# Linear attention with two dense layers: the state's products in quarters of the array, the output in two banks

**Trace summary.** One profiled execution on the slowest core, in us unless ns is written; L12 is line 12 of the kernel. 1 busy time (PEld: TensorE's weight loads), 2 busy tenths in 40 slices (PEclk: granted clock), 3 DMA queues, 4 the chain that ended last, 5 costly groups with the idle time before them and its releaser, 6 DMA issues.

```text
span 1358.1 us, 33187 instructions
## 1 busy us (share of the span) xinstructions
PE 1342.4 (99%) x12834; PEld 1243.5 (92%) x12834; DVE 851.9 (63%) x1362; ACT 738.1 (54%) x1502; POOL 966.2 (71%) x925
## 2 busy tenths in 40 slices
PE   7999999999999999999999999999999999999999
PEld 6898999999999999998999999999999999999998
DVE  8886656465664656245666666757675666666666
ACT  5655555464555545346555565555655555555552
POOL 6775645464555557388898989887987887877772
PEclk9999999999999999999999999999999999999999
DMA  9431312223131221002101010101030101011001
GB/s 331 128 113 57 113 57 92 78 74 96 57 112 58 92 71 44 13 13 70 37 24 47 24 47 23 47 23 46 24 116 24 47 25 46 24 35 34 23 12 70
DMA packets 42424, 83.72 MB, mean 62 GB/s; under 512 B 5824, under 2 KB 31168, under 8 KB 42304
## 3 DMA queue, kind: packets, MB, share of 16 engines
q1 hardware_dynamic: 42304, 82.01, 18.8%
HBM read 77.28 MB, written 4.72 MB: 60 GB/s over the span
## 4 chain that ended last, share of the span: by engine, by line
PE 93%; DVE 3%; issue 1%; ACT 1%; POOL 1%; DMA 1%; SPq 0%; DVEq 0%; ACTq 0%; POOLq 0%
PE PS L930 30%; PE PS L919 25%; PE PS L825 21%; PE PS L835 11%; PE PS L759 2%; PE PS L792 1%; PE PS L788 1%; DVE KQ L1259 1%; PE PS L771 1%; PE PS L776 0%; PE PS L806 0%; PE PS L801 0%; PE PS L763 0%; ACT QX L1029 0%; DMA KQ<-in_qka 0%
## 5 line engine op out<-in xcount | busy, mean ns | idle before, releaser
L1545 DVE SCALAR_TENSOR_TENSOR acc<-PS,prob,acc 128x384 f32<-128x384 f32 x360 | 221.6, 616 | 208.4 <-PE PS L930 208.4
L1029 ACT ACTIVATE QX<-KQ 48x256 f32<-48x256 f32 x288 | 120.9, 420 | 97.4 <-DVE KQ L1259 81.6
L1161 ACT ACTIVATE mixed<-PS 128x512 f32<-128x512 f32 x192 | 112.7, 589 | 89.8 <-PE PS L919 89.0
L1259 DVE TENSOR_TENSOR KQ<-KQ,TOT 112x512 f32<-112x512 f32 (+1 forms) x126 | 124.6, 1010 | 34.0 <-PE PS L771 18.1
L1386 DVE TENSOR_TENSOR hid<-PS,hid 128x384 f32<-128x384 f32 x96 | 53.2, 554 | 116.9 <-PE PS L825 104.3
L1189 ACT ACTIVATE mixed<-mixed 128x512 f32<-128x512 f32 x192 | 118.4, 617 | 0.0
L1629 POOL TENSOR_TENSOR hs1l<-hid,hs1h 128x384 fp32r<-128x384 f32 x48 | 56.9, 1186 | 69.8 <-ACT hs1h L1048 69.8
L1629 POOL TENSOR_TENSOR hs0l<-hid,hs0h 128x384 fp32r<-128x384 f32 x48 | 56.4, 1176 | 65.9 <-ACT hs0h L1048 65.9
L1188 ACT ACTIVATE H_1h<-mixed 128x512 fp32r<-128x512 f32 x32 | 20.3, 634 | 129.8 <-DVE mixed L1518 129.8
L1044 ACT ACTIVATE hid<-PS 128x384 f32<-128x384 f32 x96 | 47.2, 492 | 60.5 <-PE PS L825 55.7
L1596 POOL TENSOR_TENSOR row<-row 128x384 f32<-128x384 f32 x24 | 24.7, 1030 | 74.0 <-DMA V<-in_v 74.0
(11 more groups left out here) (536 smaller groups left out, 5002.8 us busy)
## 6 DMA issues: line engine op xcount, KB each, us to landing
row<-in_rows SPq DMA_DIRECT2D x24, 768.0 KB, 4.4
KQ<-in_qka SPq DMA_DIRECT2D x24, 672.0 KB, 4.8
rawA<-in_w SPq DMA_DIRECT2D x32, 384.0 KB, 3.0
rawB<-in_w SPq DMA_DIRECT2D x32, 384.0 KB, 3.2
V<-in_v SPq DMA_DIRECT2D x24, 384.0 KB, 4.9
out_y<-acc SPq DMA_DIRECT2D x24, 192.0 KB, 2.6
raw<-in_w_gate SPq DMA_DIRECT2D x3, 768.0 KB, 14.5
raw<-in_w_val SPq DMA_DIRECT2D x3, 768.0 KB, 12.4
```

What stands on the lines that cost most here:

```text
L1029: done = nc.scalar.activation(QX[p][rows, :, g, :].rearrange("d a (n t) -> d a n t", t=2 << level), right, ACT.Copy)
L1161: nc.scalar.activation(mixed[:, COPIED[g], :], PS[:, hidden_banks[HIDDEN[g]], :], ACT.Copy).then_inc(copied, 1)
L1259: dve.tensor_tensor(x, x, y, ALU.mult).then_inc(kq_ready[p], 1)
L1545: dve.scalar_tensor_tensor(out=to, in0=result, scalar=weight, in1=to, op0=ALU.mult, op1=ALU.add).then_inc(acc_ready, 1)
```

**Old kernel.**

- time, median of 3: 1359.85 us (1359.79 to 1360.36)
- profiled execution: 1359.95 us, span 1358.1 us
- PE busy: 1342.4 us, 99% of the span
- DVE, ACT, POOL busy: 63%, 54%, 71%
- chain that ended last, by engine: PE 93%, DVE 3%, others 1% or less

**Reference program.**

```python
def _attn_ref(q, k, v, alpha):
    B, H, S, D = q.shape
    state = np.zeros((B, H, D, D), dtype=np.float32)
    y = np.zeros_like(q)
    for t in range(S):
        state = alpha[:, :, t, :, None] * state + np.einsum('bhd,bhe->bhde', k[:, :, t], v[:, :, t])
        y[:, :, t] = np.einsum('bhd,bhde->bhe', q[:, :, t], state)
    return y

def reference(**kwargs):
    ...
    x = np.ascontiguousarray(attn_out.transpose(0, 2, 1, 3)).reshape(B * S, H * D)
    x = _moe_ref(x=x, **moe_kwargs)        # (sigmoid(x @ w_gate) * (x @ w_val)) @ w_out
    return _moe2_ref(x=x, **moe2_kwargs)   # sum over 4 experts of p_e * (relu(x @ w1[e]) @ w2[e])
```

**Patch.** For all but the first three steps the output task gets two adjacent PSUM banks, one for the even heads and one for the odd heads. The state's products come first, for all pairs, and each takes one head (48 rows of the partitions) and 64 of the 128 queries, against 48 columns of the state: a quarter of the array. The values' products follow, in 32-row strips as before, now alternating between the two banks. VectorE's sum of the output reads both banks. The list of tasks gets a second entry for the output and an empty one behind the state's update, so that the turn of banks closes again: 12 places to a step for 10.

```diff
@@ attention_slots @@
             if level == LEVELS:
-                tasks += [(TRK, j, 0), (YOUT, j, 0)]
+                tasks += [(TRK, j, 0), (YOUT, j, 0), (YOUT, j, 1)]
...
+    for slot in slots:
+        for j in range(STEPS_T):
+            if (STATE, j, 0) in slot:
+                slot.insert(slot.index((STATE, j, 0)) + 1, (NONE, j, 0))
     return slots
@@ in_use @@
-    return kind not in (TRK, STATE) or sc % CHUNKS < CHUNKS - 1
+    return kind != NONE and (kind not in (TRK, STATE) or sc % CHUNKS < CHUNKS - 1)
@@ attention_moe_program @@
+        def y_banks(base, j):
+            low, high = sorted(bank_of((YOUT, j, part), base) for part in range(2))
+            return PS[:, att_bank0 + low:att_bank0 + high + 1, 0:PAIRS * D].rearrange("s g (a d) -> s g a d", d=D)
@@ TensorE, task @@
-                before = before_in_bank(i, (kind, j, level), base)
-                if before:
-                    wait_count(pe, *kept(before[0], i, *before[1:]))
+                split = kind == YOUT and not is_first(i, sc)
+                for part in range(2) if split else (level,):
+                    before = before_in_bank(i, (kind, j, part), base)
+                    if before:
+                        wait_count(pe, *kept(before[0], i, *before[1:]))
...
-                    for a in range(PAIRS):
+                    for a in range(PAIRS) if not split else ():
                         for mine in sides if chunk else ():
                             pe.matmul(bank[mine, a * 2 * D:(a + 1) * 2 * D], KQ[p][0:R, 0, a, mine], state_of(i, sc - 1)[0:R, a, :],
                                       start=True, stop=False, skip_group_check=True)
...
+                    banks = y_banks(base, j) if split else None
+                    for a in range(PAIRS) if split and chunk else ():
+                        for g in range(2):
+                            mine = slice(HB * g, HB * g + D)
+                            for half in (slice(0, HC), slice(HC, C)):
+                                pe.matmul(banks[half, g, a], KQ[p][mine, 0, a, half], ST[mine, a, g * D:(g + 1) * D],
+                                          start=a == 0, stop=False, skip_group_check=True)
+                    for h in range(H) if split else ():
+                        for mine in sides:
+                            mm = pe.matmul(banks[mine, h % 2, h // 2], AT[p][:, h, mine], V[p][:, 0, h * D:(h + 1) * D],
+                                           start=not chunk, stop=True, skip_group_check=True)
                     mm.then_inc(y_done, 1)
@@ VectorE, task @@
-                    dve.tensor_tensor(ynat_of(i, sc)[:], bank[:, 0:DM], y_near[sc % 2][:], ALU.add).then_inc(y_ready, 1)
+                    if is_first(i, sc):
+                        dve.tensor_tensor(ynat_of(i, sc)[:], bank[:, 0:DM], y_near[sc % 2][:], ALU.add).then_inc(y_ready, 1)
+                    else:
+                        to, near_part_y = (t[:].rearrange("s (a g d) -> s a g d", g=2, d=D) for t in (ynat, y_near[sc % 2]))
+                        dve.tensor_tensor(to, y_banks(base, j), near_part_y, ALU.add).then_inc(y_ready, 1)
```

More of the change, by code:

```diff
@@ L80 @@
 UNBANKED = (PREP, SCALE, NEAR)
+NONE = "no product"
 AHEAD = 3
@@ L740, in task @@
                 p, chunk = buffer_of(i, sc), sc % CHUNKS
-                if kind in UNBANKED or not in_use(kind, sc) or not exists(i, sc):
+                if kind in UNBANKED or not in_use(kind, sc) or not exists(i, sc) or (kind, level) == (YOUT, 1):
                     return
                 bank = PS[:, att_bank0 + bank_of((kind, j, level), base), :]
-                before = before_in_bank(i, (kind, j, level), base)
-                if before:
-                    wait_count(pe, *kept(before[0], i, *before[1:]))
+                split = kind == YOUT and not is_first(i, sc)
[3 more added lines that the diff above has]
+                        wait_count(pe, *kept(before[0], i, *before[1:]))
                 if base == 0:
@@ L1354, in task @@
                         first_decays(sc, level)
-                elif kind == YOUT:
+                elif (kind, level) == (YOUT, 0):
                     wait_count(dve, trx_done, sc - 1 if is_first(i, sc) else per_step(i, sc, 1, 0))
@@ L1358, in task @@
                     dve.wait_ge(y_done, per_step(i, sc, 1, 1))
-                    dve.tensor_tensor(ynat_of(i, sc)[:], bank[:, 0:DM], y_near[sc % 2][:], ALU.add).then_inc(y_ready, 1)
+                    if is_first(i, sc):
+                        dve.tensor_tensor(ynat_of(i, sc)[:], bank[:, 0:DM], y_near[sc % 2][:], ALU.add).then_inc(y_ready, 1)
+                    else:
+                        to, near_part_y = (t[:].rearrange("s (a g d) -> s g a d", g=2, d=D) for t in (ynat, y_near[sc % 2]))
+                        dve.tensor_tensor(to, y_banks(base, j), near_part_y, ALU.add).then_inc(y_ready, 1)
                 elif kind == STATE:
```

**Forecast.** The prediction took TensorE to bound the kernel around the change. A gain of 3.8 us less 2.5 us of new waits gave 1.3 us off 1359.85: 1358.5 us, between 1354.8 and 1362.3.

**Outcome.** About level: a run takes 0.27% more time than it did.

The changed kernel takes 1363.24 us (median of 15 runs) against 1359.81 us for the kernel before in the same series: ratio 1.0027, 95% interval 1.0020 to 1.0034, so it is slower by 2.7 to 4.6 us.

What follows compares the result with a forecast made beforehand.

Steps and rivals of the forecast that it cites:

- TensorE sets the time: Around the change in the attention steps: TensorE busy 99% of the span, so each nanosecond saved or lost shows in the end.
- Quarter products take half the time of the strips: State products in a step: columns halved from 96 to 48, quarters overlapping four at a time, 0.68 us falls to 0.34.
- One more change of shape: Between quarters and strips in each step: one more change of the array's shape, 0.13 us, leaving 0.21 us saved a step.
- The forecast gain of 3.8 us: Attention steps: 18 of 24 gain 0.21 us each; three keep the old path, three begin a batch without state.
- The new wait: First step of seven tiles: scores wait for ScalarE's key copy; four lose 0.1 to 0.2 us, three 0.55 to 0.7.
- The strongest other side: State products: quarters of different rows don't overlap, state keeps 0.68 us, shape changes and waits add, 1364.6 us; slower had 0.20.

**Why the prediction was wrong.**

The forecast was 1358.5 us (1354.8 to 1362.3), most likely no change; the kernel is slower by 3.4 us. The main cause is the order of banks: with two of the three banks given to the output, the next level's scores take the bank of the transposed keys, and in the three steps that begin a batch TensorE stands still until ScalarE has copied these keys; this costs 0.71 us each time, 2.1 us in all. A pause in one dense group, which the new order has too and the kernel before has not, adds 0.94 us. The order of banks put into the kernel before, with no product changed, gave 1363.59 against 1359.72 us, the whole loss; the changed kernel with one bank in those three steps fell to 1360.66 against 1359.37.

- **TensorE sets the time, so that each step's gain or loss shows in the end: right for the losses.** The three waits and the pause on TensorE's chain add up to 3.08 us, and over the attention steps it falls 3.06 us behind. Of the gains less shows: most of the steps with a state that do not start a tile take 0.06 us less, and the work between them gives most of it back in pieces of about 0.03 us; why was not tried.
- **Quarter products take half the time of the strips, 0.34 for 0.68 us, since their columns are halved: wrong, and this is the step that failed.** (A quarter takes one head and 64 queries, a strip two heads and 32 queries.) It counted the moving columns alone. A quarter loads 64 columns of weights where a strip loads 32. Less the 0.13 us for the change of shape, the quarter products take 0.48 us in a step. They kept 0.46 with half of the moving columns, and fell to 0.34, the number that was forecast, only with half of the weight columns. The load's own record is 134 ns long for 64 columns and 106 to 110 for 32, so the load is the likely cause; a tile of half the width also writes half the rows of output, which was not tried apart. The Trainium skill has the rule in "TensorE: Matmul & The Clock Gate", LDWEIGHTS (loading the stationary operand): a load takes its columns divided by 1.2 in ns. By this rule of the Trainium skill 32 more columns make 27 ns, and the records differ by 24 to 28. An estimate by the same section of the Trainium skill is 53 ns a load, and, if four quarters share the time, 32 x 53 / 4 = 427 ns a step; the measured 0.46 to 0.48 us lie near it. With two quarters at work the same estimate is 0.85 us, where 0.75 was measured, so it holds only roughly.
- **One more change of shape costs 0.13 us a step: right.** The values' products take 0.82 us behind quarters and 0.68 behind strips, in the same two banks. So state and values fell from 1.49 to 1.43 us a step, 0.06 where 0.21 was forecast, and between the starts of batches, but for the one pause, the chains of the two kernels keep their distance to within 0.2 us. The forecast gain of 3.8 us is not there: 18 times 0.06 would be 1.1 us, and less the waits (2.14 and 0.36) and the pause (0.94) the 3.06 us leave a gain of 0.4.
- **The new wait costs about 2.5 us: right, in mechanism and size.** In the three steps without a state 0.71 us each was lost, forecast 0.55 to 0.7. In the steps with a state that start a tile, forecast 0.1 to 0.2, the scores take 0.41 us for 0.29 in three, 0.12 us each; the fourth lies at 78 us, where the chain runs over other engines than TensorE. Together 2.5 us.
- **Not in the sum: a stall of TensorE in the middle of a dense group, 0.94 us.** TensorE stands idle for 0.66 us of it, and nothing in the profile releases it. The 1.3 us that are left with one bank in the three steps hold it again (0.66 us idle at the same group). It also stands in the kernel with the order of banks alone (0.64 us), and not in the kernel before, so it does not need the quarters. With the order of banks kept, and only the quarter products of one half of the rows put first, it is 0.12 us. One sign points to TensorE's instructions: in the changed kernel and its variants between them 15 pauses of 0.3 to 2.8 us have no releaser, and each ends 2.2 to 2.5 us after a transfer starts on the DMA queue that the profile calls instruction. So TensorE probably waits there for instructions that come late; no run changed these transfers by themselves, and the cause stays open.
- **The strongest other side, quarters that do not overlap, 1364.6 us: near in time, wrong in mechanism.** With only one half of the rows at work at a time the products took 0.88 us, with both 0.61, so they do overlap. That the time came out near this number is luck.

**What to carry to other kernels.**

When a small product is cut into tiles of the array, count the weight columns of each tile beside its moving columns: here 64 weight columns for 32 took the products from 10.6 to 15 ns a record, and halving their 48 moving columns gave almost nothing back. Quarters that need a second PSUM bank take it from the turn of banks; before the products are costed, find for each task behind them who copied its bank last and how that engine's queue stands at that moment, above all in the steps where the work that would hide it is missing. The Trainium skill warns of this in "TensorEngine Tiling (Array Packing)", Gotcha 1: row tiling increases the pressure on PSUM; here three waits of 0.71 us were more than all that the tiles gained.

**Not expected of the hardware.**

- Halving the moving columns of a quarter product from 48 to 24 changed a step's products from 0.61 to 0.59 us. Strips of 32 queries with 48 columns run at 0.68 us for 64 records, 10.6 ns each; quarters of 64 queries at 15 ns each.
- With 288 more products in the attention (the strips in two banks) TensorE stood still for 8.0 us in seven stalls that no semaphore in the profile ends, the longest 2.8 us; each ends 2.2 to 2.4 us after a transfer starts on the queue that the profile calls instruction. Behind two of them the granted clock was 0.66 on average over 5 and 10 us. The kernel before has none in its attention steps behind 130 us.
